# The last product of a feed-forward block as seven quarter products

## What was changed

The output product g @ w_out2 of each half of the tokens is made by seven products of quarter matrices: the token axis is split in 2 (384 each), the 2048 hidden features in 2, the 512 output columns in 2. Every product takes 4 pairs of feature tiles; a step is one pair, with 2 x 3 x 3 = 18 matmuls of 256 columns. The order of products is 1, 2, 5, 6, 3, 7, 4. Sums of the hidden quarters are made by POOL and DVE, of 128x768 elements each; quarters of the output are summed out of PSUM by ACT and DVE.

The weights' quarters, their four sums, and the high and low parts of all seven are made once, during attention, one of eight tiles in each of 8 rounds, and stored to a DRAM tensor `w_split`. The output stages read them back, 2 x 256 KB a step, into a first buffer and four slots in the dead half of x. All blocks of w_out2 leave the staging buffers (56 blocks become 40).

```diff
-LAST_TWO = F2T - 2
+OUT_ORDER = (1, 2, 5, 6, 3, 7, 4)
+OUT_PAIRS = F1T // 2
+OUT_STEPS = len(OUT_ORDER) * OUT_PAIRS
+OUT_LEAD = 4
...
+        w_split = nc.dram_tensor("w_split", (OUT_PAIRS, len(OUT_ORDER), 2, P, 2 * QUAD), F32, kind="Internal").ap()
...
+            # SyncE
+            def load_split(q, i):
+                last = STEPS * q + STEPS - 1
+                k, p = out_pair(i)
+                if i == 0:
+                    for half in range(2):
+                        sp.wait_ge(s_lo[half], wide_block(last) + 1)
+                    sp.wait_ge(s_sum, 4 * last + 4)
+                elif i <= KT:
+                    sp.wait_ge(s_prod, product(last, 5 if i <= 2 else 3))
+                else:
+                    sp.wait_ge(s_step, out_step(q, i - KT) + 1)
+                for part in range(2):
+                    sp.dma_start(w_tile(q, i, part).bitcast(F32), w_split[p, OUT_SLAB[k], part]).then_inc(s_wt[w_slot(q, i)[0]], 16)
...
+            # GpSimd, in attention
+            def wq_sums(f):
+                a21, a11, a12, a22 = (stage[f % 2][:, i * QUAD:(i + 1) * QUAD] for i in range(4))
+                pool.wait_ge(s_wq_lo, f + 1)
+                nc.gpsimd.tensor_tensor(a22, a21, a22, ALU.add).then_inc(s_wq_sum, 1)
+                pool.wait_ge(s_wq_sum, 4 * f + 1)
+                nc.gpsimd.tensor_tensor(a21, a11, a21, ALU.subtract).then_inc(s_wq_sum, 1)
+                pool.wait_ge(s_wq_sum, 4 * f + 2)
+                nc.gpsimd.tensor_tensor(a11, a22, a11, ALU.subtract).then_inc(s_wq_sum, 1)
+                pool.wait_ge(s_wq_sum, 4 * f + 3)
+                nc.gpsimd.tensor_tensor(a12, a12, a11, ALU.subtract).then_inc(s_wq_sum, 1)
...
+            # ScalarE, in attention
+            def wq_high(f):
+                act.wait_ge(s_wq_in[f % 2], 16 * (f // 2 + 1))
+                if f:
+                    act.wait_ge(s_wq_out, 32 * f)
+                nc.scalar.copy(wq_hi[:], stage[f % 2][:, QUAD:]).then_inc(s_wq_hi, 1)
+            def store_wq(f):
+                act.wait_ge(s_wq_lo, f + 1)
+                cols = slice(f % 2 * QUAD, (f % 2 + 1) * QUAD)
+                for part, tile in enumerate((wq_hi, wq_lo)):
+                    act.dma_start(w_split[f // 2, 0:3, part, :, cols].rearrange("k p c -> p k c"),
+                                  tile[:].bitcast(F32).rearrange("p (k c) -> p k c", k=3)).then_inc(s_wq_out, 16)
...
+                nc.scalar.copy(b_hi0[:], stage[f % 2][:]).then_inc(s_wq_sum_hi, 1)
...
+            # VectorE, in attention
+            def wq_low(f):
+                dve.wait_ge(s_wq_hi, f + 1)
+                nc.vector.tensor_tensor(wq_lo[:], stage[f % 2][:, QUAD:], wq_hi[:].bitcast(F32), ALU.subtract).then_inc(s_wq_lo, 1)
+            def wq_sum_low(f):
+                dve.wait_ge(s_wq_sum_hi, f + 1)
+                nc.vector.tensor_tensor(b_lo0[:], stage[f % 2][:], b_hi0[:].bitcast(F32), ALU.subtract).then_inc(s_wq_sum_lo, 1)
...
+            # ScalarE and VectorE, in an output stage
+                nc.scalar.copy(pair_splits(q, i)[0], pair_tile(which, p)[:]).then_inc(s_pair_hi, 1)
...
+                nc.vector.tensor_tensor(lo, pair_tile(which, p)[:], hi.bitcast(F32), ALU.subtract).then_inc(s_pair_lo, 1)
...
+            # TensorE
-            def out_step(q, c, f):
-                if f == 0:
-                    down_banks_free(q, c)
-                wait_block(OUT_FIRST[q] + f // 2, f % 2)
-                pe.wait_ge(s_glo, down_step(q, c, f) + 1)
-                for i in range(3):
-                    mm = out_tile(q, c, f, i)
-                mm.then_inc(s_down, 1)
+            def out_tile(q, s, f, i):
+                k, p = out_pair(s)
+                g_hi, g_lo = pair_splits(q, s)
+                rows = slice(f * HALF + i * P, f * HALF + (i + 1) * P)
+                cols = slice(f * QUAD, (f + 1) * QUAD)
+                return three_passes(chain(q, k)[:, i, :], g_hi[:, rows], g_lo[:, rows], w_tile(q, s, 0)[:, cols], w_tile(q, s, 1)[:, cols],
+                                    k in (1, 2, 5, 4) and p == 0 and f == 0 and i != 1, p == OUT_PAIRS - 1 and f == 1, True)
+            def out_stage(q):
+                last = STEPS * q + STEPS - 1
+                for s in range(OUT_STEPS - 2):
+                    k, p = out_pair(s)
+                    if p == 0:
+                        chain_free(q, k)
+                    out_operands(q, s)
+                    for f in range(2):
+                        for i in range(3):
+                            mm = out_tile(q, s, f, i)
+                    mm.then_inc(s_step, 1)
+                    if s == 0:
+                        product_4(last)
+                        product_3(last)
...
```

In attention, with u the unit and (j, r) = divmod(u - 1, 3), each engine has its part of this work between its usual instructions:

```diff
+                # ScalarE
+                if r == 0:
+                    if j:
+                        store_wq_sums(2 * j - 1)
+                    if j < OUT_PAIRS:
+                        wq_high(2 * j)
+                elif r == 2:
+                    store_wq(2 * j + 1)
...
+                # VectorE
+                if r == 0 and j < OUT_PAIRS:
+                    wq_low(2 * j)
+                elif r == 1:
+                    wq_sum_low(2 * j)
...
+                if r == 1:
+                    wq_low(2 * j + 1)
+                elif r == 2:
+                    wq_sum_low(2 * j + 1)
```

More of the change, by code:

```diff
@@ L119 @@
 PRODUCTS = 7 * STEPS
[L120 to L122 removed]
+WIDE_FIRST = (8, 16, 24, 32)
+BLOCKS = 40
 LEAD = 3
@@ L125 @@
 MIXES = 16
-def block_of(n):
[L130 to L135, removed]
+OUT_ORDER = (1, 2, 5, 6, 3, 7, 4)
+OUT_PAIRS = F1T // 2
+OUT_STEPS = len(OUT_ORDER) * OUT_PAIRS
+OUT_SLAB = {1: 0, 2: 1, 4: 2, 7: 3, 6: 4, 3: 5, 5: 6}
+OUT_BANK = {2: (6, 0, 2), 3: (0, 4, 6)}
+OUT_CHAIN = {1: 0, 6: 0, 7: 0, 2: 1, 4: 1, 5: 2, 3: 2}
+OUT_LEAD = 4
+OUT_RAW = {1: 11, 2: 21, 3: 22}
+OUT_MIX = (4, 4, 5, 5, 10, 10, 11, 11, 13, 13, 15, 15, 17, 17, 19, 19, 20)
+def block_of(n):
+    return ("wide", n - WIDE_FIRST[0]) if n >= WIDE_FIRST[0] else ("fold", n)
 def wide_block(g):
@@ L175, in down_order, with out_step, prep_at, out_pair @@
 def down_order(q):
[L177 to L180, removed]
+    return ([(c, f) for c in range(2) for f in range(2)] + [(c, f) for f in range(2, F1T - 2) for c in range(2)]
+            + [(c, f) for c in range(2) for f in range(F1T - 2, F1T)])
 def down_step(q, c, f):
-    return (2 * F1T * q if q < 2 else 4 * F1T + 2 * F2T * (q - 2)) + down_order(q).index((c, f))
+    return 2 * F1T * q + down_order(q).index((c, f))
+def out_step(q, i):
+    return OUT_STEPS * (q - 2) + i
+def prep_at(u):
+    return divmod(u - 1, 3) if 1 <= u <= 3 * OUT_PAIRS + 1 else (0, None)
+def out_pair(i):
+    return OUT_ORDER[i // OUT_PAIRS], i % OUT_PAIRS
 def hidden_set(q, c, f):
@@ L309, in program @@
         gate_at = probs_at + 12 * half_size
-        gate = [sb(f"gate{i}", [P, HALF], at=gate_at + half_size * i if i < 24 else w_fold_at + half_size * (i - 24))
-                for i in range(2 * F2T)]
+        gate_pair = [sb(f"gate_pair{i}", [P, S], at=gate_at + 2 * half_size * i if i < 12 else w_fold_at + 2 * half_size * (i - 12))
+                     for i in range(F2T)]
+        gate = [gate_pair[i // 2][:, i % 2 * HALF:(i % 2 + 1) * HALF] for i in range(2 * F2T)]
         f_hi = [sb(f"f_hi{i}", [P, DM], F32R, at=gate_at + 16 * half_size + 4 * DM * i) for i in range(LEAD)]
@@ L393, in hidden, with pair_tile, pair_gated, pair_splits @@
         def hidden(q, c, f):
-            if q < 2:
-                return gate[c * F1T + f], gated(STEPS * q + f, 11 + c)
-            return gate[c * F2T + f], gated(STEPS * q + f % F1T, 11 + c + 10 * (f // F1T))
+            return gate[c * F1T + f], gated(STEPS * q + f, 11 + c)
+        def pair_tile(which, p):
+            return gate_pair[(which % 10 - 1) * F1T + (which // 10 - 1) * OUT_PAIRS + p]
+        def pair_gated(q, which, p):
+            return gated(STEPS * q + 2 * p + 1, which)
+        def pair_splits(q, i):
+            if i % OUT_LEAD == 0:
+                return pair_hi[:], pair_lo[:]
+            cols = slice((i % OUT_LEAD - 1) * S, i % OUT_LEAD * S)
+            return t_hi[q % 2][:, cols], t_lo[q % 2][:, cols]
+        def w_tile(q, i, part):
+            if i == 0:
+                return w_first[:, part, :]
+            at = (i - 1) % KT * TOK + q % 2 * S
+            return (x_hi, x_lo)[part][:, at:at + 2 * QUAD]
+        def w_slot(q, i):
+            if i == 0:
+                return 0, 32 * (q - 1)
+            r = (i - 1) % KT
+            uses = len(range(1 + r, OUT_STEPS, KT))
+            return 1 + r, 32 * (uses * (q - 2) + (i - 1) // KT + 1)
+        def chain(q, k):
+            at = OUT_BANK[q][OUT_CHAIN[k]] * 512
+            return ps[:].rearrange("p b c -> p (b c)")[:, at:at + 3 * SPAN].rearrange("p (i d) -> p i d", i=3)
+        def out_rows(q, c, half):
+            first = q % 2 * S + c * HALF
+            return out[first:first + HALF, half * SPAN:(half + 1) * SPAN].rearrange("(i p) d -> p i d", p=P)
         def stage_loads(n):
```

(144 more changed lines are left out.)

346 lines of the change are left out of this document (182 added, 164 removed).

## The computation

```python
# attention: B, H, S, D = 2, 8, 768, 64; a query and a key see each other
# only when both have the same nearest of 16 centroids
attn = softmax(where(same_cluster, q @ k.T / 8, -1e9)) @ v    # -> x: 1536 x 512
a, b = x @ w1, x @ w2                                         # 512 x 1024 each
x = (a * b @ w3) @ w_out                                      # block 1
h = x @ w_in                                                  # block 2: 512 x 2048
g = h * clip(h + 3, 0, 6) / 6
out = g @ w_out2                                              # 2048 x 512
```

## The kernel as it stood

| | before |
|---|---|
| time, median of 3 | 714.04 us |
| profiled execution: span | 712.1 us |
| PE busy | 704.0 us (99%) |
| PEld (weight loads) busy | 606.4 us (85%) |
| DVE busy | 495.6 us (70%) |
| POOL busy | 445.6 us (63%) |
| ACT busy | 391.9 us (55%) |
| DMA | 68.50 MB, mean 96 GB/s |
| chain that ended last | PE 95%, DVE 2%, DMA 1%, ACT 1% |

### Its profile

How to read it: one execution, slowest core, us unless ns; L and a number is a source line. 1 busy time by engine, 2 the same in 40 slices (tenths; PEclk the granted TensorE clock), 3 DMA queues, 4 the chain that set the end, 5 groups by cost and what they waited for, 6 DMA issues and landing times.

```text
span 712.1 us, 11835 instructions
## 1 busy us (share of the span) xinstructions
PE 704.0 (99%) x4019; PEld 606.4 (85%) x4019; DVE 495.6 (70%) x754; ACT 391.9 (55%) x808; POOL 445.6 (63%) x455
## 2 busy tenths in 40 slices
PE   8999999999999999999999999999999999999998
PEld 6787667676777767999999999999988889998886
DVE  6238787887878786677986779888865548874221
ACT  6316565665656675454454445477754447775333
POOL 5954553453353474996969969788557768853221
PEclk9999999999999999999999999999999999999999
DMA  8647755665665503121002110012212233221202
GB/s 294 188 106 209 186 121 133 164 156 143 164 157 124 110 13 82 60 78 43 15 16 89 61 60 1 31 61 87 75 48 71 75 103 120 74 76 60 72 32 90
DMA packets 41772, 68.50 MB, mean 96 GB/s; under 512 B 10224, under 2 KB 17904, under 8 KB 41712
## 3 DMA queue, kind: packets, MB, share of 16 engines
q1 hardware_dynamic: 36048, 64.81, 31.9%
q10 hardware_dynamic: 5664, 2.93, 1.4%
HBM read 44.07 MB, written 3.19 MB: 66 GB/s over the span
## 4 chain that ended last, share of the span: by engine, by line
PE 95%; DVE 2%; DMA 1%; ACT 1%; issue 1%; SPq 0%
PE ps L1381 21%; PE ps L1383 21%; PE ps L1382 21%; PE ps L1507 9%; PE ps L1493 9%; PE ps L1481 5%; PE ps L1483 4%; PE ps L1450 1%; DMA wo_raw<-in_wo 1%; DVE neg_max L1163 1%; DVE g_lo L1299 1%; PE ps L1467 0%; PE ps L1415 0%; ACT probs L803 0%; PE ps L1421 0%
## 5 line engine op out<-in xcount | busy, mean ns | idle before, releaser
L638 POOL TENSOR_TENSOR b_lo<-stage,b_hi 128x512 fp32r<-128x512 f32 x94 | 111.3, 1185 | 101.9 <-ACT b_hi L886 101.7
L1299 DVE TENSOR_TENSOR g_lo<-gate,g_hi 128x384 fp32r<-128x384 f32 x96 | 83.7, 879 | 64.9 <-ACT g_hi L975 64.8
L1163 DVE TENSOR_REDUCE neg_max<-ps 128x1 f32<-128x768 f32 x96 | 91.2, 952 | 24.2 <-PE ps L1483 24.0
L803 ACT ACTIVATE probs<-ps,neg_max 128x768 f32<-128x768 f32 x96 | 86.7, 903 | 31.5 <-DVE neg_max L1163 30.8
L975 ACT CAST g_hi<-gate 128x384 fp32r<-128x384 f32 x96 | 49.2, 514 | 90.4 <-PE ps L1383 90.4
L1493 PEld LDWEIGHTS ps<-ident,probs 128*128 128x128 f32 x576 | 65.2, 140 | 17.7 <-issue 8.3
L1493 PE MATMUL ps<-ident,probs 128*128 128x128 f32 x576 | 78.1, 277 | 0.0
L1184 DVE TENSOR_TENSOR sum_lo<-sum_raw,sum_hi 128x768 fp32r<-128x768 f32 x64 | 65.5, 1026 | 14.4 <-ACT sum_hi L862 14.1
L595 POOL TENSOR_TENSOR x_lo<-x_raw,x_hi 128x384 fp32r<-128x384 f32 x15 | 15.3, 1018 | 95.8 <-PE ps L1493 70.0
L1224 DVE COPY probs_t<-ps 128x512 f32<-128x512 f32 x96 | 64.0, 682 | 16.1 <-PE ps L1493 15.7
L1383 PE MATMUL ps<-b_hi,g_lo 128*128 128x512 f32 x192 | 74.8, 390 | 0.0
(11 more groups left out here) (129 smaller groups left out, 1846.1 us busy)
## 6 DMA issues: line engine op xcount, KB each, us to landing
stage<-in_wio SPq DMA_DIRECT2D x64, 256.0 KB, 2.6
qk_ops<-qk_split SPq DMA_DIRECT2D x32, 384.0 KB, 5.6
stage<-in_w SPq DMA_DIRECT2D x46, 256.0 KB, 3.1
qk_raw<-in_qk SPq DMA_DIRECT2D x16, 384.0 KB, 4.9
qk_ops<-qk_split SPq DMA_DIRECT2D x32, 192.0 KB, 5.2
v_raw<-in_v SPq DMA_DIRECT2D x16, 192.0 KB, 2.6
recip_all<-recip_rows SPq DMA_DIRECT2D x32, 96.0 KB, 3.0
out<-out_sb ACTq DMA_DIRECT2D x11, 256.0 KB, 2.2
```

Of the source, the lines that this page charges most:

```text
L638: nc.gpsimd.tensor_tensor(b_lo[n % 2][:, cols], stage[n % 2][:, cols], b_hi[n % 2][:, cols].bitcast(F32), ALU.subtract).then_inc(s_lo[half ...
L803: nc.scalar.activation(probs[g % PROBS][:].rearrange("p (a b) -> p a b", a=2), scores[g % 2], ACT.Exp, bias=neg_max[:, g:g + 1], scale=1.0 ...
L1163: nc.vector.tensor_reduce(neg_max[:, g:g + 1], scores[g % 2], AX.XY, ALU.max, negate=True).then_inc(s_max, 1)
L1299: nc.vector.tensor_tensor(g_lo[i][:], hidden(q, c, f)[0][:], g_hi[i][:].bitcast(F32), ALU.subtract).then_inc(s_glo, 1)
```

## Forecast, written ahead of the run

The prediction took TensorE to bound the kernel: 714.0 us, less 9.6 saved in the output stages, plus 4 lost in attention and 1 for stage changes, about 709.4. It predicted 709.5 us, range 703.5 to 717 us.

## On the chip

Slower: a run takes 8.3% more time than it did.

The kernel after takes 773.39 us, median of 4 runs (769.44 to 779.18), against 713.53 us before in 4 runs beside them: a ratio of 1.083 with a 95% interval of 1.078 to 1.089. It is slower by some 60 us.

The account below looks back on a forecast made before the run.

Parts of the forecast that it names:

- a 256-column matmul costs about 119 ns: Output stages: each narrower matmul at 119 ns, just above the weight load's pace; 1,008 of them take 120 us.
- TensorE bounds the kernel: Whole kernel: TensorE sets the time, being busy throughout three sampled stretches, 160 to 200, 380 to 420, 655 to 700 us.
- The strongest way to the other side: Output stages: matmuls wait for weight loads, 135 ns each, stage 136 us, kernel 725 us; slower overall given 0.19.
- 4 us lost: Attention: VectorE, from 32 to about 37 of 40 us busy, delays exponentials and stretches some units; 4 us in all.
- 1 us: Changes of stage and first splits of the output stages: may cost 1 us.
- 9.6 us: Output stages: 1,008 matmuls in 120 us replace 576 in 129.6 us, saving 9.6 us.
- The stages' DMA share: Output stages: reading 28 x 512 KB in 60 us, 245 GB/s, a share of about 0.7, holds with four steps of lead.

## Review

### Why the prediction was wrong

**The main cause of the measured outcome** is the preparation of the output weights in attention, and in it the stores of the split parts, issued by ScalarE. Of the 60 us, the output stages alone account for 10 (723.7 us with the new output stages and no preparation, the stages reading one stored pair again and again). With all computing but without 30 of the 32 stores the kernel took 740.1 us; with the stores but without the computing 752.5 us; with all of it, but the stores issued by GpSimd, 743.9 us instead of 773.4 us. So 29 to 33 us hang on those stores and on the engine that issues them, 16 us on the casts, differences and sums, 10 us on the output stages.

**That a 256-column matmul costs about 119 ns: right.** That TensorE bounds the kernel was true before (95% of the chain that ended last) and no longer after (66%). The timeline of TensorE in the first output stage after (start, length shown, instruction):

```profile
573.62 0.28 PE L1633 MATMUL ps<-x_hi,t_hi 128*128 128x256 f32 x1
573.74 0.28 PE L1634 MATMUL ps<-x_lo,t_hi 128*128 128x256 f32 x1
...
577.68 0.28 PE L1634 MATMUL ps<-x_lo,t_hi 128*128 128x256 f32 x1
577.80 0.28 PE L1635 MATMUL ps<-x_hi,t_lo 128*128 128x256 f32 x1
```

35 intervals in 4.18 us are 119.4 ns. The weight load shown with 190 ns doesn't hold it up, as two loads in attention that started 110 ns apart had told. The strongest way to the other side that was named, a weight load too slow for 256 columns and 725 us in all, did not happen. The kernel became slower, by far more than that, for other reasons.

**The step that failed: "4 us lost" in attention.** It was taken from VectorE's busy share (32 of 40 us, plus 21 us of new work). It measured 47.5 us: the first matmul of the first narrow product starts at 381.2 us in place of 333.6. The new instructions were not priced too low (VectorE's differences of 768 columns took 0.95 us where 1.15 was taken). Two things were missed.

The larger one, some 29 us, is that a store also costs the engine that issues it and all that stands behind it. The prediction counted the 32 stores as bytes only: 14.7 MB on top of a DMA share of 0.65. Their issues took 24.0 us on ScalarE, whose exponentials hand on to TensorE. The issues of the small store of reciprocals, behind them, rose from 5.6 to 14.1 us, and SyncE, which waits for that store, issued the mask rows late. With the large stores issued by GpSimd 29.5 us came back. With that small store alone moved to GpSimd's queue 10.4 us came back, or 8.7 us against the kernel before beside each; it is one run, and four runs of the kernel after lie 9.7 us apart. The bytes were not the trouble: from 57 to 270 us 224 GB/s went through with GpSimd as the issuer, 204 with ScalarE. What is left open is how the 29.5 us divide. Moving the stores also turned 14,848 packets into 4,096 and let the large stores land sooner (medians of 4.0 to 6.4 us in place of 5.0 to 9.5), and no run has one without the other.

The Trainium skill ("DMA: Bandwidth & Descriptors", section "Issuing engines are not separate DMA queues") says that issuing from several engines saves only sequencer time, "which is usually small relative to the DMA itself". The first half agrees with the reciprocals' store, which landed no sooner from another queue (7.5 us against 7.0), and not with the large stores, which landed sooner from GpSimd's. The second half agrees for the large stores (issues of 0.37 to 2.35 us against those landings), but it is about the transfer, not the kernel: here that time was on an engine that TensorE waits for.

Part of these 29 us is TensorE's clock. After a stretch in which it was busy 10.6 of 15 us, it was granted 0.79 of full speed over the next 15 us (columns: stretch, length, busy us and instructions of TensorE, its weight loads, VectorE, ScalarE and GpSimd, then granted clock, DMA share, GB/s):

```profile
80.00:95.00 15.00, 10.61 (x75) 7.88 (x74) 11.59 (x18) 6.72 (x14) 7.08 (x9) 0.98 0.81 229
95.00:110.00 15.00, 14.53 (x78) 8.93 (x78) 9.36 (x15) 6.62 (x15) 3.12 (x5) 0.79 0.45 115
```

A mean of 0.79 between the two levels, 2.4 and 1.2 GHz, is 0.42 of the stretch at the lower one. Over 57 to 327 us the mean is 0.94, so 12% or 32 us at half rate, which costs at most 16 us. With ScalarE's stores and none of the computing the mean over 57 to 270 us is 0.96, or 17 us at half rate, at most 8.5 of the 28.8 us that the stores cost there. The kernels without stores and with GpSimd's stores have 1.00 in attention, so this cost goes with the stores' stalls; how much of the 29 us it is was not isolated.

The smaller thing, 16 us, is the computing. It was priced by its length and the engine's free share. But an inserted difference stands between two row maxima in VectorE's list, and a cast between two exponentials in ScalarE's, and each can push back what follows by its whole length where no slack lies at that place. That reading is argued, not tested apart. What is measured, with the computing and without the stores: VectorE at 86% (182 of 213 us) and TensorE standing for 13 us, where without any preparation it stood for 2.3.

**The second step that failed: "1 us" for the output stages' changes.** With no preparation in attention the kernel took 723.7 us against 713.5 before: the output stages cost 10.2 us net, where 9.6 us less 1 us were to be gained. Entering each output stage takes 2.6 us longer, because the first pair's split is in ScalarE's list only after the last wide step, where before the first two splits were made ahead:

```profile
567.80 0.36 PE L1633 MATMUL ps<-w_first,pair_hi 128*128 128x256 f32 x1 [2.50 <-DVE pair_lo L1528]
```

The halt is followed by a stretch at the lower clock, 1.2 GHz (0.50 in the row, same columns), where the kernel before had full clock:

```profile
569.00:571.00 2.00, 2.00 (x12) 2.00 (x11) 2.00 (x2) 0.00 (x0) 1.04 (x2) 0.50 0.00 0
```

And the first output stage took 75.3 us from first to last matmul, where 504 matmuls at 119 ns and 12 of the wide product at 172 ns are 62.1 us. In it TensorE stood 7.1 us for VectorE, in three halts, and 1.5 us for loads of split weights, and it had the lower clock for 6.8 us in two stretches, which cost at most 3.4 us. VectorE is behind most of it. Its 128x768 differences take 0.95 us alone; beside GpSimd's sums most took 1.2 to 2.6 us, though some stayed at 0.95:

```profile
576.73 0.95 DVE L1528 TENSOR_TENSOR pair_lo<-gate_pair,pair_hi 128x768 fp32r<-128x768 f32 x1
...
586.66 2.30 DVE L1528 TENSOR_TENSOR t_lo<-gate_pair,t_hi 128x768 fp32r<-128x768 f32 x1 [1.20 <-ACT t_hi L1181]
```

From 605 to 630 us VectorE was busy all 25 us and TensorE 17.9, so VectorE was the one that TensorE waited for, and it waited for nobody. With GpSimd's sums left out (and no preparation in attention) the kernel took 713.7 instead of 723.7 us, and the first stage 65.5 instead of 74.7 us; VectorE's 42 differences of the later steps, over both stages, went from 63.5 to 44.5 us, and TensorE stood 1.0 us in the first stage and had one stretch of lower clock in place of two. That leaves the kernel 1.8 us over the 711.9 us of before beside it. The Trainium skill ("SBUF — State Buffer", section "Who interferes with whom") states that a VectorE instruction with two inputs in SBUF contends with a GpSimd one that reads SBUF, through a shared port pair that it calls an exclusive lock, while `tensor_reduce` never does on trn2. The trace agrees: the row maxima (which read PSUM) take 952 ns on average in both kernels, the two-input differences vary from 0.95 to 2.6 us. The prediction weighed DMA bandwidth in this stage and said nothing of VectorE, whose list was the one that filled.

**The stages' DMA share, forecast at about 0.7,** came near: 0.67 at 215 GB/s in a part of the first, 0.81 at 260 GB/s in the second, where TensorE was nearly full. TensorE waited for these loads twice in the first stage, 1.5 us in all, and once in the second, 0.35 us.

### What to carry to other kernels

Price a transfer three times: its bytes, its issue on the engine that gives it out (here up to 2.35 us), and what waits behind it, in that engine's list and in the list of whoever waits for its landing. Put bulk stores on an engine that the critical chain doesn't pass, and small stores that somebody waits for on another.

An engine busy 80% of the time on a tightly interleaved chain has no 20% to give away. Look at how the instructions alternate with those of the engine that sets the end, and try the insertion without its stores and without its computing before building the rest.

A saving on TensorE is worth its size only if the other engines keep its new pace: the 18 matmuls of a 256-column step use up a split pair in 2.1 us, and VectorE's difference for one, 0.95 us alone, took up to 2.6 us beside GpSimd.

### What the runs showed of the hardware

- A DMA issue by ScalarE took 0.37 to 0.41 us for the first of two stores and up to 2.35 us for the second, and 2.54 us at most for a 3 KB one right behind them; with the large stores gone from that queue the 3 KB issue took at most 0.41 us. That the issue of the same small store gets longer with large stores ahead of it was not expected.
- 4,096 packets carried 14.68 MB when GpSimd issued the stores; in ScalarE's queue the same stores made 14,848. Issue on GpSimd took 0.76 us each for the 384 KB stores of the low parts.
- A small store did not land sooner from another engine's queue (7.5 us against 7.0 us) while large stores were under way, but did when these were issued by GpSimd (5.6 us).
- TensorE's lower clock came in attention in the kernels with ScalarE's stores (mean 0.94 to 0.96), and in neither of the two that had gaps in attention but no large stores on ScalarE (1.00, with TensorE busy 200 and 197 of 213 us).
- The halt of 2.50 us ahead of an output stage is the same at all 14 entries, two in each of the seven kernels with the new output stages. At ten of them a stretch at the lower clock began within 2 us of the stage's first matmul; at four the clock stayed full.
